# Block-diagonal attention products issued as 64x64 quadrants, with the chunk loop written out

### What does this kernel compute?

```python
for t in range(S):                                  # S = 768, B, H = 4, 8, D = 48
    kt, vt, bt = k_n[:, :, t], v[:, :, t], beta[:, :, t, None]
    y[:, :, t] = np.einsum('bhd,bhde->bhe', q[:, :, t], state)
    v_old = np.einsum('bhde,bhd->bhe', state, kt)
    state = state + bt[:, :, :, None] * np.einsum('bhd,bhe->bhde', kt, vt - v_old)
...
x = _moe_ref(x=attention_rows, **moe_kwargs)        # top-2 of 8 experts, 384 -> 1024 -> 384
return _moe2_ref(x=x, **moe2_kwargs)                # dense 384 -> 2048 -> 384
```

### What does the change do?

`job` is kept for the products of full width 128. The steps X0 to X3, U, Y and S call the new `quadrants`, which takes two groups at once. It waits until both groups' banks are free, then issues, for each unit, the 64x64 block of one group's matrix and the other 64x64 block of the other group's, into two different banks, and in a second phase the blocks that are left. Both banks are reported full in the second phase, at its last unit. The loop over chunks 2 to 7 is written out on all engines.

```diff
--- before.py
+++ after.py
@@ -310,7 +310,7 @@
             last = NCH - 1
             for c in (0, 1):
                 body(0, c, True, True, True)
-            with eng.Fori(1, NCH // 2 - 2) as i:
+            for i in range(1, NCH // 2 - 2):
                 body(i, 0, True, True, True)
                 body(i, 1, True, True, True)
             for c in range(STATIC, NCH):
@@ -806,17 +806,29 @@
 
         @block.tensor
         def _(pe):
-            def job(i, p, j, pairs, width, start_only=False):
-
+            def job(i, p, j, pairs, width):
                 b, r = place(i, p, j)
                 wait(pe, drained[b], r)
                 for x in range(4):
-                    n = 0
                     for lhsT, rhs in pairs:
-                        last = nc.tensor.matmul(banks[b][:, width * x:width * x + width], lhsT(x), rhs(x),
-                                                start=(n == 0), stop=(n == len(pairs) - 1))
-                        n += 1
+                        last = nc.tensor.matmul(banks[b][:, width * x:width * x + width], lhsT(x), rhs(x), start=True, stop=True)
                 last.then_inc(filled[b], 1)
+
+            def quadrants(i, p, j, g0, g1, pairs, width):
+                spots = [place(i, p, j + g) for g in (g0, g1)]
+                for b, r in spots:
+                    wait(pe, drained[b], r)
+                for phase in range(2):
+                    for x in range(4):
+                        cols = slice(width * x, width * x + width)
+                        for at, g in enumerate((g0, g1)):
+                            half = (phase + at) % 2
+                            part = slice(C * half, C * half + C)
+                            for n, (lhsT, rhs) in enumerate(pairs):
+                                last = nc.tensor.matmul(banks[spots[at][0]][part, cols], lhsT(4 * g + x)[part, part], rhs(4 * g + x)[part, :],
+                                                        start=(n == 0), stop=(n == len(pairs) - 1))
+                            if phase == 1 and x == 3:
+                                last.then_inc(filled[spots[at][0]], 1)
 
             def turn(i, p, j, src):
                 b, r = place(i, p, j)
@@ -860,16 +872,15 @@
 
             def x_first(i, p, *gs):
                 pe.wait_ge(r_ready, 2 * i + p + 1)
-                for g in gs:
-                    job(i, p, JX0 + g, [(lambda x: TT[:, 4 * g + x, :], lambda x: R[p][:, 4 * g + x, :])], D2)
+                quadrants(i, p, JX0, *gs, [(lambda u: TT[:, u, :], lambda u: R[p][:, u, :])], D2)
 
             def x_step(i, p, jx, jp, *gs):
                 for g in gs:
                     if jx == JX1:
                         got(i, p, JG + g)
                     got(i, p, jp + g)
-                    src = X0 if jx == JX1 else X
-                    job(i, p, jx + g, [(lambda x: GT[:, 4 * g + x, :], lambda x: src[:, 4 * g + x, :])], D2)
+                src = X0 if jx == JX1 else X
+                quadrants(i, p, jx, *gs, [(lambda u: GT[:, u, :], lambda u: src[:, u, :])], D2)
 
             def turn_w(i, p, *gs):
                 for g in gs:
@@ -885,7 +896,7 @@
                             got(i - 1, 1, JS + g)
                     else:
                         got(i, 0, JS + g)
-                    job(i, p, JU + g, [(lambda x: WT[:, 4 * g + x, :], lambda x: St[:, 4 * g + x, :])], D)
+                quadrants(i, p, JU, *gs, [(lambda u: WT[:, u, :], lambda u: St[:, u, :])], D)
 
             def late_kq(i, p, g):
                 if is_late(i, p - 1):
@@ -896,12 +907,11 @@
                     if is_late(i, p - 1):
                         got(i, p - 1, JKQ + g)
                     got(i, p, JU + g)
-                    job(i, p, JY + g, [(lambda x: qT[p][:, 4 * g + x, :], lambda x: St[:, 4 * g + x, :]),
-                                       (lambda x: PT[:, 4 * g + x, :], lambda x: Un[:, 4 * g + x, :])], D)
+                quadrants(i, p, JY, *gs, [(lambda u: qT[p][:, u, :], lambda u: St[:, u, :]),
+                                          (lambda u: PT[:, u, :], lambda u: Un[:, u, :])], D)
 
             def s_step(i, p, *gs):
-                for g in gs:
-                    job(i, p, JS + g, [(lambda x: kbd[p][:, 4 * g + x, :], lambda x: Un[:, 4 * g + x, :])], D)
+                quadrants(i, p, JS, *gs, [(lambda u: kbd[p][:, u, :], lambda u: Un[:, u, :])], D)
 
             def route(i, p, n):
                 if not isinstance(i, int):
```

### What does the profiler show before the change?

How to read it: one execution, slowest core, us unless ns; L and a number is a source line. 1 busy time by engine, 2 the same in 40 slices (tenths; PEclk the granted TensorE clock), 3 DMA queues, 4 the chain that set the end, 5 groups by cost and what they waited for, 6 DMA issues and landing times. The chain is left out here.

```text
span 1675.8 us, 28365 instructions
## 1 busy us (share of the span) xinstructions
PE 1545.0 (92%) x10784; PEld 1491.6 (89%) x10785; DVE 657.0 (39%) x1399; ACT 456.7 (27%) x1033; POOL 522.3 (31%) x598
## 2 busy tenths in 40 slices
PE   5799999999999938299999999999959999999998
PEld 5799999999999938199999999999948898988987
DVE  6355545555554403422222222222343334334332
ACT  2233322223333102222222222222223323323232
POOL 6544223344431540466144162353231010110000
PEclk9899889999999658599999999999979999999999
DMA  4333323333312222633131312331321111111000
GB/s 81 62 68 73 66 50 73 75 75 75 75 20 44 72 105 76 225 113 109 60 113 39 130 58 92 122 122 38 124 79 33 39 29 38 38 28 38 0 20 19
DMA packets 181456, 117.00 MB, mean 70 GB/s; under 512 B 136880, under 2 KB 170272, under 8 KB 180992
## 3 DMA queue, kind: packets, MB, share of 16 engines
q1 hardware_dynamic: 168752, 68.67, 17.5%
q0 software_dynamic: 12624, 47.19, 8.2%
HBM read 70.21 MB, written 45.61 MB: 69 GB/s over the span
## 5 line engine op out<-in xcount | busy, mean ns | idle before, releaser
L1366 DVE SCALAR_TENSOR_TENSOR hlo<-mbank,hhi 128x256 fp32r<-128x256 f32 x232 | 98.5, 425 | 354.3 <-ACT hhi L1319 354.3
L1319 ACT ACTIVATE hhi<-mbank 128x256 fp32r<-128x256 f32 x232 | 89.2, 384 | 368.5 <-PE mbank L1405 368.5
L1255 POOL TENSOR_TENSOR whi<-raw,unit 128x6144 fp32r<-128x6144 f32 x8 | 83.4, 10425 | 279.2 <-PE mbank L1418 265.1
L1418 PE MATMUL mbank<-whi,hhi 128*128 128x384 f32 x464 | 162.0, 349 | 0.0
L1600 DVE SCALAR_TENSOR_TENSOR xall<-xall,mbank 128x512 f32<-128x512 f32 x96 | 66.1, 689 | 237.4 <-ACT xall L1536 237.4
L1418 PE MATMUL mbank<-wlo,hhi 128*128 128x384 f32 x464 | 157.9, 340 | 0.0
L1418 PE MATMUL mbank<-whi,hlo 128*128 128x384 f32 x464 | 157.1, 339 | 0.0
L816 PE MATMUL bank<-X,GT 128*128 128x96 f32 x1152 | 145.9, 282 | 3.0 <-issue 1.9
L816 PEld LDWEIGHTS bank<-X,GT 128*128 128x128 f32 x1152 | 139.9, 199 | 3.6 <-issue 2.3
L471 POOL TENSOR_TENSOR Aoff<-Araw,maskoff 128x512 f32<-128x512 f32 x48 | 59.6, 1274 | 260.6 <-PE bank L816 260.1
L1536 ACT ACTIVATE xall<-mbank,three 128x512 f32<-128x512 f32 x96 | 66.1, 689 | 269.2 <-PE mbank L1635 267.8
(11 more groups left out here) (216 smaller groups left out, 3099.7 us busy)
## 6 DMA issues: line engine op xcount, KB each, us to landing
raw<-in_moe_w POOLq DMA_DIRECT2D x14, 1536.0 KB, 9.6
expert_out<-zero SPq DMA_DIRECT2D x10, 1344.0 KB, 8.8
xin<-expert_in SPq DMA_DIRECT2D x30, 384.0 KB, 3.2
expert_out<-yb SPq DMA_DIRECT2D x29, 384.0 KB, 2.5
kraw<-in_k SPq DMA_DIRECT2D x48, 96.0 KB, 2.6
qbd<-in_q SPq DMA_DIRECT2D x48, 96.0 KB, 2.7
vraw<-in_v SPq DMA_DIRECT2D x48, 96.0 KB, 2.7
out<-xall SPq DMA_DIRECT2D x48, 96.0 KB, 2.1
```

The source lines that it names most:

```text
L1255: nc.gpsimd.tensor_tensor(whi[par][:, :], raw[:, :], unit[:, 0:1].to_broadcast([P, WC]), ALU.mult).then_inc(hi_split, 1)
L1319: nc.scalar.activation(hhi[:, f, :], bank[b][:, 0:TE], ACT.Relu).then_inc(hhi_done[b], 1)
L1366: nc.vector.scalar_tensor_tensor(out=hlo[:, f, :], in0=bank[b][:, 0:TE], scalar=0.0, in1=hhi[:, f, :].bitcast(F32), op0=ALU.max, op1=ALU.s ...
L1418: last = nc.tensor.matmul(bank[6 + r][:, 0:DM], h[:, f, r * P:(r + 1) * P], w[par][:, WH + f * DM:WH + (f + 1) * DM], start=(f == 0 and n ...
```

### How fast was the old version?

| what | us |
|---|---|
| median of the runs before (lowest, highest) | 1651.09 (1649.16, 1653.01) |
| span of the profiled execution | 1675.8 |
| TensorE busy in it | 1545.0 (92%) |
| VectorE, ScalarE, GpSimd busy in it | 657.0, 456.7, 522.3 |
| attention stage in it | about 0 to 680 |

### What was predicted before the run?

TensorE was taken to bound attention: 10.7 us less per chunk, 4 to 5 us back as waits, net 6 us, 66 us over 11 chunks, 10 to 15 us lost beside the scatter: 1600 us, 8 in 10 between 1535 and 1710 us.

### Faster or slower?

The edit saved 4.3% of the run time.

The changed kernel took 1585.35 us (median of 2 runs, 1584.16 to 1586.54) against 1651.09 us, a ratio of 0.957 with a 95% interval of 0.945 to 0.969. Run again later beside the experiments (4 runs, 1573.72 to 1588.39) it took 1584.35 us against 1652.33 us, ratio 0.966 (0.956 to 0.977). Every ratio leaves out the executions in the slower of the two states that a kernel's runs show, so it can differ from the quotient of the medians beside it. The kernel before scatters widely, from 1627 to 1671 us over all its runs beside the experiments. Its first profiled execution (span 1675.8 us) lies above that range, so two spans must not simply be subtracted here.

What follows compares the result with a forecast made beforehand.

Steps and rivals of the forecast that it cites:

- TensorE bounds the stage, and the 128-column weight load sets the pace: Attention stage: TensorE busy 98 to 100% from 200 to 500 us; about 112 ns per record, whatever the right side's width.
- A pair costs the larger of the halved load and the stream of the right side, 84 ns for 96 columns and 56 ns for 48: 256 touched records per chunk: 28.6 us become 10.8 us wide plus 7.2 us narrow if quadrants overlap, 10.7 us less.
- Waits give back 4 to 5 us per chunk, net 6 us: Waits for both banks' evictions: about 1 us at each of three lead steps, a little elsewhere; net gain 6 us.
- Net 66 us over eleven chunks, 10 to 15 us of it lost beside the scatter: Whole attention stage: 6 us net per chunk over 11 chunks, less 10 to 15 us, giving about 1600 us.
- this danger: Denser, unrolled code starves TensorE for instructions outside the scatter too, pushing toward a slower kernel; no size given.
- The loss beside the scatter: Near 600 us TensorE already starves for instructions while a scatter runs; 10 to 15 us of the gain end there.
- If the quadrants do not overlap, about 1770 us: Rival: 96-column records cost 84 ns, twice as many; 7 us more per chunk plus 3 us waits; slower by over 2%: 0.30.

### Why was the prediction right, and where its sum was not?

The main cause: the block-diagonal products are issued as 64x64 blocks that alternate between two quadrants of TensorE, and two such blocks run at the same time. A pair of 96-column records (a record is one pass of a product in the trace) takes 83 ns and a pair of 48-column ones 60 ns in place of 112 ns. With the same instructions kept in one quadrant at a time a single such record took 82 and 58 ns, and the kernel 1769.67 us, slower than before; with the loop written out alone it took 1650.07 us, ratio 0.991 (0.984 to 0.999). So a gain is there only with the overlap.

It is not the whole of the 66 us. The mean granted clock of TensorE differs from execution to execution, and the kernel before had the lower one more often: 0.936 to 0.964, where the change had 0.961 to 0.966. Executions of the kernel before at 0.961 and 0.962 took 1631.9 to 1633.6 us, those of the change 1584.2 to 1588.4 us. At one clock the change is thus worth about 47 us; the other 18 to 19 us of the difference between the medians go with the clock, and no run shows why the clock was higher.

Point by point:

- "TensorE bounds the stage, and the 128-column weight load sets the pace": right. In the kernel before its records followed one another without a gap, 112 ns apart at 48, 96 and 128 columns, and a 48-column product with half the weight columns and no overlap needed 58 ns, about half of it.
- "A pair costs the larger of the halved load and the stream of the right side, 84 ns for 96 columns and 56 ns for 48": right, 83 and 60 ns, and a pair costs what one record costs alone. The 28.6 us of touched records became 128 x 83 + 128 x 60 ns = 18.3 us, 10.3 us less per chunk against 10.7 us forecast.
- "Waits give back 4 to 5 us per chunk, net 6 us": here the sum was off. A chunk at full clock and without a long wait for instructions went from 44.45 to 40.5 us, 4 us net, so 6.3 us came back. The waits themselves were smaller than forecast: 0.57 to 0.67 us in place of 1 us at each of the three lead steps, where only four transposes lie between two steps of the same groups. With both quadrants of a unit writing one bank and each group waited for and reported by itself the chunk was 37.65 us. With the joint wait and report put back (a step waits for both groups' banks at its start and reports both at its end, as in the change) it was 40.3 us: 2.6 us are their price. The other 3.5 us stand in the rows as 0.1 to 0.5 us at each of the 16 places where a block of 64x64 products meets one of 128x128 (the longest hold a short wait too); the kernel before has no change of shape and no such gaps. The forecast had no term for them. They were counted from the rows and not tested by a run of their own. The Trainium skill names such a cost: "TensorEngine Tiling (Array Packing)", section "Key Properties", says that a change of tiling mode drains TensorE; the trace agrees as far as such gaps go.
- "Net 66 us over eleven chunks, 10 to 15 us of it lost beside the scatter": the total came near by luck. Four us in eleven chunks are 44 us, and the measured gain is 66 us. Comparing the change's second profile (span 1586.6 us) with that profile of the kernel before whose span, 1650.0 us, is nearest to the median, the gap is 3.7 us over chunk 0, 37.6 us in chunks 1 to 7, 18.5 us in chunks 8 and 9, 2.4 us in chunks 10 and 11 together: 62 us of the 63 us between the spans. In chunks 1 to 9 nine times the undisturbed 4.2 us (44.7 less 40.5) explains 38 of 56 us. The rest fits the clock: the kernel before had a mean granted clock of 0.94 over 333.8 us and 0.91 over 116.8 us, being busy all the time, the change 0.98 over 296.2 us and 1.00. An estimate from these figures, the missing share of the clock times the length, is 30 us lost before and 6 us after. TensorE falls to its 1.2 GHz level for some 10 us at a time there (16 transposes in 3.4 us where 1.8 us are usual), four times in chunks 1 to 7 of that profile. Against it stand waits for instructions in the change, 11.5 us in these nine chunks (2 of them in the undisturbed chunk already) against 1.9 us before; the prediction named this danger. 38 and 24 us less some 7 us are 55 of the 56 us. The forecast had no term for the clock. What sets it and what makes TensorE wait for instructions was not changed by a run and stays open.
- The loss beside the scatter (the MoE's data movement that GpSimd issues during chunks 10 and 11): the starving for instructions that the prediction read from the first profile was in one of four profiles with products of full size (the kernel before three times, the loop alone once). It is no fixed term. Something was lost there all the same, but in another way: two chunks gained 2.4 us and not 8. The change waits 9.6 us for evictions in them, the kernel before 1.4 us, and after the last product of attention TensorE waits 4.6 us until GpSimd is through, in place of 0.7 us. Both are read from rows; no run moved the scatter.
- "If the quadrants do not overlap, about 1770 us": that kernel was built and took 1769.67 us. The agreement is in part luck. An undisturbed chunk grew by 7.2 us (44.45 to 51.7 us) and not by the 10 us of the forecast, 87 us over twelve chunks; the mean granted clock of that kernel's executions was 0.925 to 0.932, where the kernel before at its median had 0.950, and by the same estimate that is 32 to 44 us more.

The step that the forecast did not ask about is the change's own premise, that the two quadrants must write different banks. They need not. With both quadrants of a unit written to one bank, each group waited for and reported by itself, the kernel took 1546.31 us (ratio 0.937, 0.932 to 0.941); one bank with the joint wait and report took 1581.06 us, near the change's 1584 us. The two banks bought nothing, and the pairing of groups that they forced cost 35 us. From there all other block-diagonal products as quadrants gave 1535.89 us, when TensorE began to wait for ScalarE (1.87 us at one step of a chunk), and packing their results in half the columns gave 1524.16 us (ratio 0.930, 0.926 to 0.935). In these last kernels 11 to 12 us go into the wait for GpSimd after attention.

### What carries over to other kernels?

Block-diagonal fp32 products whose records start at one pace whatever their width are bound by the weight load, as here at 112 ns for 48 to 128 columns: issue the blocks as 64x64 quadrants and alternate between two quadrants that share neither rows nor columns. Alternate inside one output bank and report each bank as soon as it is full; a pairing across banks makes both evictions start late, and a step that depends on them waits (35 us here). After that look at what the faster engine waits for (here evictions, instructions, and GpSimd's scatter at the end of the stage), and read the gain of one undisturbed chunk and the granted clock separately: compare executions with the same mean granted clock before a difference of medians is put down to the change.

### What did the runs show of the hardware that was not expected?

- Two 64x64 fp32 products in diagonal quadrants overlap as well into one PSUM bank as into two: 32 records in 1.35 against 1.33 us.
- Inside one quadrant a 64x64 record of width 96 needs 82 ns and one of width 48 needs 58 ns; alternating between two diagonal quadrants it is 41.6 and 29.8 ns, so a pair costs what one record does.
- A product of full size next to one of 64x64 costs 0.1 to 0.5 us at the change of shape, some 3.5 us in a chunk with 16 changes (counted from rows, not isolated by a run).
- The granted clock fell to half for some 10 us at a time while TensorE was busy without a break (10.30 of 10.30 us at 0.50). The kernel with more, shorter waits of TensorE had the higher clock: 0.98 against 0.94 over seven chunks. But the kernel with one bank and a report per group was busy for 260.46 of 263.60 us and had 1.00, so idle time alone does not explain the clock; what does stays open.
